# Whole output products instead of two halves of 64 rows, and filler matmuls between the heads of the first batch

### Which function is being tuned?

```python
for t in range(S):
    new_re = ar * S_re - ai * S_im
    new_im = ar * S_im + ai * S_re
    kv = np.einsum('bhd,bhe->bhde', k[:, :, t], v[:, :, t])
    S_re, S_im = (new_re + kv, new_im)
    y[:, :, t] = np.einsum('bhd,bhde->bhe', q[:, :, t], S_re)
...
h = np.maximum(xt @ w_tok1, 0.0) @ w_tok2
u = x + h.transpose(0, 2, 1)
h2 = np.maximum(u @ w_ch1, 0.0) @ w_ch2          # MLP 1, result u + h2
...
ch = np.maximum(xn @ w_ch1, 0.0) @ w_ch2         # MLP 2, result x + ch
```

### What does the change do?

Each product of `outputs` is issued once over all 128 output rows, in place of two with 64 stationary columns each. In batch 0, `outputs` also issues one filler after heads 0, 2, 4 and 6 of each chunk, 24 in all. The calls in batches 1 to 3 issue no filler.

```diff
-            def outputs(n, part):
+            def outputs(n, part, busy=None):
...
                 for h in range(part * HB, (part + 1) * HB):
-                    cols = slice(h * D, (h + 1) * D)
-                    for lo in range(0, P, P // 2):
-                        last = nc.tensor.matmul(y_ps[lo:lo + P // 2, cols], masked[:, h * P + lo:h * P + lo + P // 2], v_head(n, h),
-                                                start=True, stop=n % NT == 0)
+                    yh = y_ps[:, h * D:(h + 1) * D]
+                    last = nc.tensor.matmul(yh, masked[:, h * P:(h + 1) * P], v_head(n, h), start=True, stop=n % NT == 0)
                     if n % NT:
-                        for lo in range(0, P, P // 2):
-                            last = nc.tensor.matmul(y_ps[lo:lo + P // 2, cols], rows[:, n % 2, h, lo:lo + P // 2], state[:, n % 2, cols],
-                                                    start=False, stop=True)
+                        last = nc.tensor.matmul(yh, rows[:, n % 2, h, 0:P], state[:, n % 2, h * D:(h + 1) * D], start=False, stop=True)
+                    if busy and h % 2 == 0:
+                        busy()
                 last.then_inc(outputs_ready, 1)
...
-                outputs(n, 0)
-                outputs(n, 1)
+                outputs(n, 0, keep_busy)
+                outputs(n, 1, keep_busy)
```

### What does the profiler show before the change?

How to read it: one execution, slowest core, us unless ns; L and a number is a source line. 1 busy time by engine, 2 the same in 40 slices (tenths; PEclk the granted TensorE clock), 3 DMA queues, 4 the chain that set the end, 5 groups by cost and what they waited for, 6 DMA issues and landing times.

```text
span 956.4 us, 15179 instructions
## 1 busy us (share of the span) xinstructions
PE 863.5 (90%) x6280; PEld 831.8 (87%) x6280; DVE 469.3 (49%) x821; ACT 414.7 (43%) x767; POOL 21.6 (2%) x39
## 2 busy tenths in 40 slices
PE   0748868899989999989999999899999999999998
PEld 0637757898988998988998999899999999999998
DVE  5866566656657665666674363434313312322121
ACT  6757266656746666637664342222211211211111
POOL 1000000000000000000000000000000000000000
PEclk9977998999999999999999999999999999999999
DMA  9936943444434335614445160000002002000000
GB/s 369 182 54 87 291 77 76 76 75 100 92 83 76 76 76 116 98 61 76 86 66 99 57 217 1 1 1 1 25 1 75 16 10 75 1 26 26 1 25 25
DMA packets 46839, 71.07 MB, mean 74 GB/s; under 512 B 5040, under 2 KB 38064, under 8 KB 46256
## 3 DMA queue, kind: packets, MB, share of 16 engines
q1 hardware_dynamic: 46768, 70.09, 31.7%
HBM read 42.86 MB, written 8.26 MB: 53 GB/s over the span
## 4 chain that ended last, share of the span: by engine, by line
PE 67%; DVE 12%; ACT 11%; DMA 4%; issue 3%; SPq 2%; DVEq 0%; ACTq 0%
PE bank L330 19%; PE bank L332 19%; PE bank L331 19%; PE bank L1229 3%; DMA rows<-hats 3%; ACT L594 2%; PE bank L1212 2%; PE bank L1220 2%; PE bank L1247 2%; DMA x_u<-in_re_rows_dram 1%; ACT hidden L693 1%; SPq L463 1%; DVE scratch L905 1%; DVE scratch L893 1%; PE bank L1251 1%
## 5 line engine op out<-in xcount | busy, mean ns | idle before, releaser
L984 DVE SCALAR_TENSOR_TENSOR hidden<-bank,hidden 128x384 fp32r<-128x384 f32 x192 | 106.9, 557 | 344.6 <-ACT hidden L693 344.6
L693 ACT ACTIVATE hidden<-bank 128x384 fp32r<-128x384 f32 x192 | 93.8, 488 | 342.8 <-PE bank L332 342.4
L330 PE MATMUL bank<-ch,hidden 128*128 128x384 f32 x576 | 198.6, 345 | 0.0
L332 PE MATMUL bank<-ch,hidden 128*128 128x384 f32 x576 | 194.2, 337 | 0.0
L331 PE MATMUL bank<-ch,hidden 128*128 128x384 f32 x576 | 193.6, 336 | 0.0
L330 PEld LDWEIGHTS bank<-ch,hidden 128*128 128x128 f32 x576 | 108.6, 189 | 2.3 <-issue 0.3
L331 PEld LDWEIGHTS bank<-ch,hidden 128*128 128x128 f32 x576 | 108.8, 189 | 0.0
L332 PEld LDWEIGHTS bank<-ch,hidden 128*128 128x128 f32 x576 | 108.8, 189 | 0.0
L330 PE MATMUL bank<-turned_x,ch 128*128 128x384 f32 x288 | 102.5, 356 | 1.9 <-DVE turned_x L1068 1.9
L332 PE MATMUL bank<-turned_x,ch 128*128 128x384 f32 x288 | 97.7, 339 | 0.0
L331 PE MATMUL bank<-turned_x,ch 128*128 128x384 f32 x288 | 97.4, 338 | 0.0
(11 more groups left out here) (165 smaller groups left out, 1511.4 us busy)
## 6 DMA issues: line engine op xcount, KB each, us to landing
rows<-hats SPq DMA_DIRECT2D x126, 128.5 KB, 4.7
a_t<-in_a_rows_dram SPq DMA_DIRECT2D x20, 384.0 KB, 5.0
qk_t<-in_qk_rows_dram SPq DMA_DIRECT2D x19, 384.0 KB, 5.7
v_t<-in_v_cols_dram SPq DMA_DIRECT2D x24, 192.0 KB, 5.0
plain_ch<-in_moe_w_ch_dram SPq DMA_DIRECT2D x6, 768.0 KB, 11.0
out_dram<-x_u SPq DMA_DIRECT2D x24, 192.0 KB, 2.0
x_kept_dram<-x_u SPq DMA_DIRECT2D x18, 192.0 KB, 3.5
x_u<-x_kept_dram SPq DMA_DIRECT2D x18, 192.0 KB, 3.2
```

Of the source, the lines that this page charges most:

```text
L330: nc.tensor.matmul(ps, lhs_h, rhs_h, start=first, stop=False, skip_group_check=True)
L332: return nc.tensor.matmul(ps, lhs_l, rhs_h, start=False, stop=final, skip_group_check=True)
L693: nc.scalar.activation(hid_h[:, m % NHID, :], hid_ps[m % 2][:, 0:HALF], ACT.Relu).then_inc(hidden_rounded, 1)
L984: nc.vector.scalar_tensor_tensor(out=hid_l[:, m % NHID, :], in0=hid_ps[m % 2][:, 0:HALF], scalar=0.0, in1=hid_h[:, m % NHID, :].bitcast(F3 ...
```

### How fast was the old version?

| | |
|---|---|
| median of 3 runs | 959.81 us (958.15 to 960.95) |
| profiled execution | 958.15 us, span 956.4 us |
| TensorE matmul busy | 863.5 us (90%) |
| VectorE, ScalarE busy | 469.3 us (49%), 414.7 us (43%) |
| mean granted TensorE clock | 0.973 |
| L1247, masked scores times v, 64 stationary columns | 768 instructions, 228 ns each |
| L1251, q rows times state, 64 stationary columns | 640 instructions, 222 ns each |
| L1261, chunk state, 96 stationary columns | 320 instructions, 247 ns each |
| L1212, filler | 86 instructions, 484 ns each |

### What was expected?

TensorE was taken to bound batches 1 to 3; 12 to 14 us there, 2 to 3 for batch 0's products, 3 for fillers, less 1 or 2 for the clock, made about 18 us: 977 us, range 968 to 990.

### Faster or slower?

The kernel now needs 1.5% more time.

The changed kernel takes 973.22 us (971.75 to 978.96, four runs) against 959.68 us: a ratio of 1.0152, 95% interval 1.0115 to 1.019. By the medians that is slower by 13.5 us, by the ratio by 14.6. The profiled execution took 970.12 us, with a span of 968.3 us against 956.4.

A forecast was written before the change was run, and what follows sets the result against it.

The forecast's parts named there:

- batches 1 to 3 were put at 12 to 14 us: Batches 1 to 3: 264 of the 352 products, each dearer by 46 to 98 ns, add 12 to 26 us, summed as 12 to 14.
- the whole products of batch 0 were put at 2 to 3: Batch 0: its 88 full products add 4 us, of which 2 to 3 us enter the sum.
- The price of one product: In `outputs`: two full instructions cost 166 ns, at worst 218 ns, instead of 120 ns for the halved form.
- All on TensorE's path: Batches 1 to 3: TensorE bounds the kernel, so the 12 to 26 us of added product work count in full.
- waits of up to 4.07 us: Batch 0: TensorE waits for other engines up to 4.07 us at once, so added work is paid only in part.
- The fillers: Batch 0: 24 more matmuls at about 0.24 us each, 6 us, half counted since waits follow: 3 us.
- 1 or 2 us from the clock: A better granted clock may give back 1 or 2 us, subtracted from the sum.
- The way to a faster kernel: Full form paces at 53 ns or less, fillers keep the clock high from 41 to 160 us: about 953 us, chance 0.07.

### Why was the prediction right, and where its sum was not?

The prediction was slower by 18 us, 977 us in a range of 968 to 990. Measured were 973.22 us, slower by 13.5. The direction held and the time lies in the range. Its own terms add up to 15 to 19 us, of which it took 18. That the sum came so near is luck: batches 1 to 3 were put at 12 to 14 us and cost about 3, the whole products of batch 0 were put at 2 to 3 and cost about 10.

**The main cause: a whole product costs TensorE nearly twice a halved one, and batch 0 pays for it.** With whole products in batch 0 alone, and nothing else changed, the kernel took 970.59 us, 10.1 us more than the kernel before had beside it, a ratio of 1.0102 (1.0085 to 1.0119) where the change has 1.0152. With whole products in batches 1 to 3 alone the ratio was 1.0027 (1.0008 to 1.0047), although three quarters of the products lie there. With whole products everywhere and no new fillers it was 1.0113 (1.009 to 1.0135), which the sum of the two parts, 1.0129, fits.

**The price of one product was right at its upper bound, not at the lower one.** A product is two instructions. The prediction took 83 ns for one from the product with 96 stationary columns, 166 ns for a product, and named 218 ns as the worst case; its 12 to 14 us lie at the lower bound. The trace shows 0.22 us (324.33 to 324.55 us), the pace of the product with 128 stationary and 128 moving columns, although this one moves only 48. The halves took 0.12 us for the same product. The Trainium skill, in the page "TensorE: Matmul & The Clock Gate", section "LDWEIGHTS (loading the stationary operand)", gives a weight load as columns divided by 1.2 in ns whatever the rows, by which an estimate is 107 ns for 128 columns and 80 for 96. The traces are near it (about 110 and 83 ns from start to start), as they would be if the load set the pace; no run here takes the load and the product apart. The Trainium skill's page "TensorEngine Tiling (Array Packing)", section "Theoretical Speedup", states that up to twice the speed is to be had where a dimension is 64 or less; with the stationary side cut to 64 columns the traces show 0.12 against 0.22 us.

**The edges of the halves were left out.** A call of `outputs` for four heads with its edges grew from 1.34 to 1.88 us, by 0.54 us, and not by the 0.8 us that eight products at 0.1 us would make. A call without the state grew by only 0.11 us. The halves lose about 0.1 us on entering and again on leaving them. Batches 1 to 3 have thirty calls at 0.54 and six at 0.11 us, 17 us of added work, still above the prediction's 12 to 14.

**"All on TensorE's path" was the step that failed.** The prediction booked the added work of batches 1 to 3 in full, because TensorE was busy for 339 of 360 us there. But the remaining idle time is waits for ScalarE, VectorE and DMA, whose work is the same in both kernels and runs on while TensorE is busy. In batches 1 to 3 the three largest waits fell from 29.0 to 21.2 us. Behind one such wait, of 2.29 us, the kernel before ran ten matmuls at 0.32 us from start to start instead of 0.17. With the wait at 1.77 us the changed kernel stayed at the upper of the two levels, and the granted clock of batch 1 was 0.94 instead of 0.93. The same pair of waits stands at the end of batch 2, whose clock was 1.00 instead of 0.98. In the traces these batches took 3.3 us more in place of 17. By estimate, shorter waits are worth 8 us of the difference and the clock some 4 us, from 0.01 over 153 us and 0.02 over 139 us; about 2 us aren't assigned.

**That the work's place counts, and not its being whole products, was shown by two runs with useless matmuls and the products left halved.** Some 17 us of them in one lump ahead of the first of a chunk's two calls of `outputs` made the kernel 12.1 us slower (1.0126). About as much, half ahead of each call, made it 2.9 us slower (1.003). The wait for x split into its two parts (`turned_x`) was 2.3 us at its longest with the lump and 1.7 with the split. So the giving back isn't a merit of whole products. The lump had five matmuls of 512 columns and the split twice four of 320; that the place alone makes the difference is argued. Of the 9 us between their two traces 7 lie in batches 1 to 3, 4 as longer waits and 3 as longer busy time, and 2 elsewhere, where the two kernels are alike. The mean granted clock goes the same way: 0.973 or 0.974 in the four runs with the lump, 0.975 to 0.979 in the seven with the split. Why the lump's waits shrink so much less stays open.

**In batch 0 the price was underrated, and the clock worked the other way.** The prediction had 4 us, of which 2 to 3 would count, since waits of up to 4.07 us would take up the rest. The calls of a chunk went from 2.00 to 3.50 us, about 8 us over batch 0. Besides, with whole products in batch 0 alone its granted clock fell from 0.87 to 0.80, and behind the products of one chunk six fillers took 2.91 us instead of 1.63. TensorE was busy for 81.7 us of batch 0 instead of 67.1, and its idle time fell only from 22.2 to 19.8 us. The longest wait there, which the prediction did not count, is one for ScalarE:

```profile
57.27 0.90 PE L1220 MATMUL bank<-ident,rows 96*128 96x96 f32 x4 [8.99 <-ACT scratch L660]
```

With whole products in batch 0 alone the longest is still 9.0 us. So whole products in batch 0 cost about 10 us. How that divides into their own work and the clock no run takes apart; over the whole kernel the mean granted clock was 0.963 to 0.967 in the four runs with them and 0.970 to 0.972 in the ten of the kernel before beside them, by estimate some 6 us of 960.

**The fillers.** The prediction had 24 at 0.24 us, half counted, 3 us, less 1 or 2 us from the clock. Between whole products one costs 0.23 us. The clock of batch 0 was 0.90 with them and 0.81 without. With them the kernel measured 1.0152 (1.0115 to 1.019), without them 1.0113 (1.009 to 1.0135): what they add in the end stays open, anything from nothing to about 8 us. Between halved products a filler costs about 0.55 us, and 24 of them put into the kernel before, and nothing else, made it slower by 0.72% (0.53 to 0.92). The Trainium skill, page "TensorEngine Tiling (Array Packing)", section "Key Properties", states that changing the tiling mode drains TensorE; by that rule a filler between halves drains it twice, and the trace is in line with it: some 0.3 us more for each.

**The way to a faster kernel**, at about 953 us, was that whole products pace at 53 ns an instruction, as a bound on loading weights would allow. They pace at about 110, and no run shows such a bound at 53 ns.

### What carries over to other kernels?

Read what small matmuls cost from the distance of their starts, not from their number: two halves with 64 stationary columns were cheaper than one whole product (0.12 against 0.22 us), and a matmul of another form between them cost more than twice what it cost elsewhere. Before added or removed TensorE work is booked at its full price in a stretch that is 94% busy, look at what the last 6% wait for and at the clock behind each wait: 17 us of work cost 3 us when half stood ahead of each call, and 12 in one lump. The share of busy time says little of it: in batch 0, with more idle time, the work was paid in full.

### What did the runs show of the hardware that was not expected?

- The granted clock can fall behind a run of whole products of 48 moving columns: with them in batch 0 and no fillers between them, `chunk_state` behind one chunk's products took 2.55 us instead of 1.52, and the clock of the batch was 0.80 (0.81 with whole products everywhere). It did not fall behind each such run. With a filler after every second head it was 0.90.
- In the eight traces the wait for x split into its parts, at the ends of batches 1 and 2, was 2.29 or 2.30 us eight times and 1.70 to 1.77 us eight times. The lower level followed within six products in seven of the first eight and in none of the others. The exception is the end of batch 2 with the lump: 2.29 us, and the clock stayed.
- A 512-column matmul between matmuls with 64 stationary columns costs about 0.55 us, between whole ones 0.23 us.
